# Attention and two feed-forward networks in split fp32: two stationary operands read with strides of 2 and 16 words, one moving operand read backwards

### Which function is being tuned?

```python
def _attn_ref(q, kv, w_sr):                  # q (2, 12288, 128), kv (2, 384, 32, 128)
    kv_pool = kv.reshape(B, H // 4, 4, W // 4, 4, C).mean(axis=(2, 4))
    k = v = kv_pool.reshape(B, -1, C) @ w_sr # 768 keys
    s = (q @ k.transpose(0, 2, 1)) / np.sqrt(C)
    a = np.exp(s - s.max(-1, keepdims=True))
    a /= a.sum(-1, keepdims=True) + 1e-09
    return a @ v
...
x = attention.reshape(24576, 128)
h = x @ moe_w_in                             # 128 x 2048
x = (h * np.cos(h)) @ moe_w_out              # 2048 x 128
h = x @ moe2_w_in                            # 128 x 2048
return (h / (1 + np.exp(-1.702 * h))) @ moe2_w_out
```

### What was edited?

The two arrays of 4 x 2048 columns (w_hi, w_lo) become four arrays, one for each weight matrix, each with both parts. In w1_in and w2_out a tile stays contiguous. In w1_out the hi and lo words alternate, so a tile is read with a step of 2 words. In w2_in the tile index runs fastest, so a tile is read with a step of 16 words. In up1 the moving operand is read from its last column to its first, and the output is written from its last column to its first. GpSimd writes the split weights into these places, one 128-column tile at an instruction instead of 256 columns, in a loop that is now unrolled. The order of matmuls and what they wait for are as before, but that the count of split pieces is 64.

```diff
-    w_hi = put("w_hi", [P, 4 * F], F32R)
-    w_lo = put("w_lo", [P, 4 * F], F32R)
+    w1_in_sb = put("w1_in_sb", [P, 2 * F], F32R)
+    w1_out_sb = put("w1_out_sb", [P, 2 * F], F32R)
+    w2_in_sb = put("w2_in_sb", [P, 2 * F], F32R)
+    w2_out_sb = put("w2_out_sb", [P, 2 * F], F32R)
     ident = put("ident", [P, P], F32)
...
-    w1_in_hi, w1_in_lo = weight(w_hi, 0), weight(w_lo, 0)
-    w1_out_hi, w1_out_lo = tiles(w_hi, 1), tiles(w_lo, 1)
-    w2_in_hi, w2_in_lo = weight(w_hi, 2), weight(w_lo, 2)
-    w2_out_hi, w2_out_lo = tiles(w_hi, 3), tiles(w_lo, 3)
+    w1_in_all = w1_in_sb[:, :].rearrange("p (l t c) -> p l t c", c=P, t=FT)
+    def w1_in_tile(t, low):
+        return w1_in_all[:, low, t, :]
+    w1_out_all = w1_out_sb[:, :].rearrange("p (t c l) -> p t c l", c=P, l=2)
+    def w1_out_tile(t, low):
+        return w1_out_all[:, t, :, low]
+    w2_in_all = w2_in_sb[:, :].rearrange("p (l c t) -> p l c t", c=P, t=FT)
+    def w2_in_tile(t, low):
+        return w2_in_all[:, low, :, t]
+    w2_out_all = w2_out_sb[:, :].rearrange("p (l t c) -> p l t c", c=P, t=FT)
+    def w2_out_tile(t, low):
+        return w2_out_all[:, low, t, :]
+    placed = (w1_in_tile, w1_out_tile, w2_in_tile, w2_out_tile)
...
-                at = bass.ds(m * WP_COLS, WP_COLS)
-                if part == 0:
-                    nc.gpsimd.tensor_copy(w_hi[:, at], w_raw[:, at]).then_inc(w_hi_ready, 1)
-                else:
-                    pool.wait_ge(w_hi_ready, m + 1)
-                    nc.gpsimd.tensor_tensor(w_lo[:, at], w_raw[:, at], w_hi[:, at].bitcast(F32),
-                                            ALU.subtract).then_inc(w_split, 1)
+                for k in range(2):
+                    n, t = divmod(2 * m + k, FT)
+                    hi, lo = placed[n](t, 0), placed[n](t, 1)
+                    x = weight(w_raw, n)[:, t * P:(t + 1) * P]
+                    if part == 0:
+                        nc.gpsimd.tensor_copy(hi, x).then_inc(w_hi_ready, 1)
+                    else:
+                        pool.wait_ge(w_hi_ready, 2 * m + k + 1)
+                        nc.gpsimd.tensor_tensor(lo, x, hi.bitcast(F32),
+                                                ALU.subtract).then_inc(w_split, 1)
...
             pool.wait_ge(unscaled, F // WP_COLS)
-            with pool.Fori(0, SPLIT_ROUNDS) as r:
+            for r in range(SPLIT_ROUNDS):
                 for p in range(ROUND):
...
                 for k in range(2):
-                    f = (p % PAIRS * 2 + k) * P
-                    last = product(h1[at][:, k * TOK:(k + 1) * TOK], w1_in_hi[:, f:f + P],
-                                   w1_in_lo[:, f:f + P], x1_hi[n][:, :], x1_lo[n][:, :],
+                    f = p % PAIRS * 2 + k
+                    last = product(h1[at][:, k * TOK:(k + 1) * TOK][:, ::-1], w1_in_tile(f, 0),
+                                   w1_in_tile(f, 1), x1_hi[n][:, ::-1], x1_lo[n][:, ::-1],
                                    True, True)
...
                     t, f = slice(k * TOK, (k + 1) * TOK), p % PAIRS * 2 + k
-                    last = product(y1_ps, w1_out_hi[:, f, :], w1_out_lo[:, f, :],
+                    last = product(y1_ps, w1_out_tile(f, 0), w1_out_tile(f, 1),
                                    g1_hi[p % 4][:, t], g1_lo[p % 4][:, t],
...
                 for k in range(2):
-                    f = (p % PAIRS * 2 + k) * P
-                    last = product(h2[at][:, k * TOK:(k + 1) * TOK], w2_in_hi[:, f:f + P],
-                                   w2_in_lo[:, f:f + P], x2_hi[n][:, :], x2_lo[n][:, :],
+                    f = p % PAIRS * 2 + k
+                    last = product(h2[at][:, k * TOK:(k + 1) * TOK], w2_in_tile(f, 0),
+                                   w2_in_tile(f, 1), x2_hi[n][:, :], x2_lo[n][:, :],
                                    True, True)
...
                     t, f = slice(k * TOK, (k + 1) * TOK), p % PAIRS * 2 + k
-                    last = product(y2_ps, w2_out_hi[:, f, :], w2_out_lo[:, f, :],
+                    last = product(y2_ps, w2_out_tile(f, 0), w2_out_tile(f, 1),
                                    g2_hi[p % 2][:, t], g2_lo[p % 2][:, t],
                 if p % PAIRS == PAIRS - 1:
```

More of the change, by code:

```diff
@@ L390, in _ @@
                     save_x1(r * 2 + (n + 21), 1 - n)
-            sp.wait_ge(w_split, WEIGHT_PIECES)
+            sp.wait_ge(w_split, 2 * WEIGHT_PIECES)
             for c in range(2):
@@ L667, in _ @@
                         if i == 0:
-                            pe.wait_ge(w_split, WEIGHT_PIECES)
+                            pe.wait_ge(w_split, 2 * WEIGHT_PIECES)
                         pe.wait_ge(exp_done, B * SB - 1 + i)
```

### What does the profiler show before the change?

How to read it: one execution, slowest core, us unless ns; L and a number is a source line. 1 busy time by engine, 2 the same in 40 slices (tenths; PEclk the granted TensorE clock), 3 DMA queues, 4 the chain that set the end, 5 groups by cost and what they waited for, 6 DMA issues and landing times.

```text
span 2699.7 us, 42501 instructions
## 1 busy us (share of the span) xinstructions
PE 2660.9 (99%) x13342; PEld 2254.2 (83%) x13342; DVE 2097.2 (78%) x2761; ACT 1917.9 (71%) x2473; POOL 2029.2 (75%) x1904
## 2 busy tenths in 40 slices
PE   7999999989999999999999999999999999999998
PEld 6999999977888888888888888888888888888886
DVE  6888888877777777777777777777777777777774
ACT  4777777776777777777777777777777777777775
POOL 2887677558778778787877787787778777777872
PEclk9999999999999999999999999999999999999999
DMA  7323222200000000000000000000000000000000
GB/s 193 71 48 82 71 47 48 57 20 5 16 8 16 9 14 16 8 16 8 16 8 16 8 16 12 11 16 8 16 8 16 8 16 8 16 14 10 16 4 12
DMA packets 220707, 67.64 MB, mean 25 GB/s; under 512 B 204544, under 2 KB 204672, under 8 KB 219776
## 3 DMA queue, kind: packets, MB, share of 16 engines
q1 hardware_dynamic: 220672, 67.21, 11.0%
HBM read 42.01 MB, written 25.17 MB: 25 GB/s over the span
## 4 chain that ended last, share of the span: by engine, by line
PE 96%; DVE 1%; ACT 1%; POOL 1%; issue 0%; SPq 0%; DMA 0%; ACTq 0%; POOLq 0%
PE psum L552 30%; PE psum L553 30%; PE psum L554 30%; PE psum L678 5%; POOL g_lo L537 0%; DVE g_lo L1027 0%; DMA kv_all<-in_kv 0%; ACT turns L843 0%; ACT g_hi L853 0%; SPq L337 0%; ACT g L855 0%; DVE g L1022 0%; ACT g_hi L860 0%; DVE neg_max L934 0%; PE psum L635 0%
## 5 line engine op out<-in xcount | busy, mean ns | idle before, releaser
L537 POOL TENSOR_TENSOR g_lo<-g,g_hi 128x512 fp32r<-128x512 f32 x768 | 1122.0, 1461 | 75.3 <-ACT g_hi L860 14.9
L1027 DVE TENSOR_TENSOR g_lo<-g,g_hi 128x1024 fp32r<-128x1024 f32 x384 | 597.8, 1557 | 437.8 <-ACT g L855 432.1
L534 POOL CAST g_hi<-g 128x512 fp32r<-128x512 f32 x754 | 534.2, 708 | 360.6 <-DVE g L1022 360.6
L853 ACT ACTIVATE g_hi<-psum 128x1024 fp32r<-128x1024 f32 x384 | 395.9, 1031 | 439.5 <-PE psum L554 439.5
L552 PE MATMUL psum<-g_hi,w_lo 128*128 128x512 f32 x1536 | 600.4, 391 | 15.5 <-POOL g_lo L537 6.3
L552 PE MATMUL psum<-x_hi,w_lo 128*128 128x512 f32 x1536 | 602.2, 392 | 1.6 <-DVE g L1022 1.5
L554 PE MATMUL psum<-x_hi,w_hi 128*128 128x512 f32 x1536 | 598.6, 390 | 0.0
L553 PE MATMUL psum<-x_lo,w_hi 128*128 128x512 f32 x1536 | 598.5, 390 | 0.0
L554 PE MATMUL psum<-g_hi,w_hi 128*128 128x512 f32 x1536 | 598.2, 389 | 0.0
L553 PE MATMUL psum<-g_lo,w_hi 128*128 128x512 f32 x1536 | 598.2, 389 | 0.0
L1022 DVE TENSOR_TENSOR g<-psum,g 128x512 f32<-128x512 f32 x768 | 490.6, 678 | 0.1
(11 more groups left out here) (74 smaller groups left out, 3037.3 us busy)
## 6 DMA issues: line engine op xcount, KB each, us to landing
q_blocks<-in_q SPq DMA_DIRECT2D x192, 64.0 KB, 2.2
x_dram<-x_out SPq DMA_DIRECT2D x48, 256.0 KB, 2.3
x_raw<-x_dram SPq DMA_DIRECT2D x48, 256.0 KB, 2.8
out<-y_blocks SPq DMA_DIRECT2D x192, 64.0 KB, 2.3
kv_all<-in_kv SPq DMA_DIRECT2D x4, 1536.0 KB, 11.3
kv_all<-in_kv SPq DMA_DIRECT2D x5, 1024.0 KB, 7.5
w_raw<-in_moe_w_in SPq DMA_DIRECT2D x2, 1024.0 KB, 7.1
kv_all<-in_kv SPq DMA_DIRECT2D x2, 512.0 KB, 9.6
```

What stands on the lines that cost most here:

```text
L534: nc.gpsimd.tensor_copy(g1_hi[p % 4][:, t], g1[p % 4][:, t]).then_inc(g1_hi_ready, 1)
L537: nc.gpsimd.tensor_tensor(g1_lo[p % 4][:, t], g1[p % 4][:, t], g1_hi[p % 4][:, t].bitcast(F32), ALU.subtract).then_inc(g1_lo_ready, 1)
L853: nc.scalar.activation(g2_hi[p % 2][:, :], h2[buffer2(j)], ACT.Silu, scale=GELU)
L1027: nc.vector.tensor_tensor(g2_lo[p % 2][:, :], g2[p % 2][:, :], g2_hi[p % 2][:, :].bitcast(F32), ALU.subtract).then_inc(g2_lo_ready, 1)
```

### How long did it take before?

| | before |
|---|---|
| measured time | 2703.36 us |
| profiled execution: own time, span | 2701.59 us, 2699.7 us |
| PE (matmul) busy | 2660.9 us, 99% of the span, 13342 matmuls |
| PEld (weight load) busy | 2254.2 us, 83% |
| DVE (VectorE) busy | 2097.2 us, 78% |
| POOL (GpSimd) busy | 2029.2 us, 75% |
| ACT (ScalarE) busy | 1917.9 us, 71% |
| mean granted TensorE clock | 0.999 of 2.4 GHz |

### Did it help?

The kernel now needs 2.2% more time.

| | before | after |
|---|---|---|
| measured time | 2703.36 us | 2761.91 us (2761.55 to 2762.27) |
| ratio to before | | 1.0217, 95% interval 1.0173 to 1.0261 |
| profiled execution: own time, span | 2701.59, 2699.7 us | 2761.55, 2759.6 us |
| PE busy, share | 2660.9 us, 99% | 2721.5 us, 99% |
| PEld busy, share | 2254.2 us, 83% | 2385.6 us, 86% |

The account below looks back on a forecast made before the run. The prediction took TensorE as the bound, with 96% of the chain of waits. It summed 2703 + 0 (loads) + 0 (stream) + 2 (GpSimd) = 2705 us and predicted 2706 us, range 2697 to 2900 us.

Parts of the forecast that it names:

- The bound and the stage: Whole kernel: TensorE holds 96% of the chain of waits; loads or stream cost only beyond the networks' 0.23 us per matmul.
- the slack: Networks: a contiguous load occupies at most 0.12 us, leaving about 0.11 us under a 512-column matmul; under about double is hidden.
- The rival that was priced: up2: step-of-16 load takes 0.36 us and sets the pace, 300 us more, near 3000 us; no chance of its own.
- So is the step of 2: Networks, weight loads with a step of 2 words: hidden under the 512-column matmul, 0 us.
- The backward stream at the same pace: up1: reading and writing the same words in descending order keeps the pace, 0 us; no row showed it.
- The feared half speed: up1: backward stream at half speed costs 490 us, near 3190 us; held less likely than the slow load, no number given.
- GpSimd: Attention stage, weight split: some 30 us more than 43 us, spread over 32 steps; TensorE sees 0 to 3 us.

### Why was the prediction right only in part?

Forecast: TensorE sets the end, every new pattern is hidden or free, 2706 us, most likely within 2%, with a range of 2697 to 2900 us. Measured: 2761.91 us, 58.6 us or 2.2% slower.

- The bound and the stage were right. TensorE holds 97% of the chain after, the attention does as many matmuls in its first 500 us (3566 before, 3569 after), and the whole cost is in the pace of the networks, 233.9 ns a matmul instead of 227.0.
- The largest of three causes is the weight load with a step of 16 words. With that pattern alone the kernel takes 2738.01 us against 2701.48, 36.5 us more; the backward stream alone costs 21.2 us and the step of 2 alone 16.9 us. With every product done in halves of 256 columns the load with the step of 16 held its path for 222 ns, against at most 119.5 ns for a contiguous one, and with 384 columns up2 still started a matmul only every 225 ns while contiguous down2 was at 176. At the kernel's own 512 columns up2 went from 229 to 238.5 ns.
- The failed step is the slack. The prediction took the distance of loads in the attention (0.12 us) from the distance of the 512-column matmuls (0.23 us), concluded that a load that costs less than about double is hidden, and put 0 us for it into the sum. The load took 222 ns, which is about double and still less than the 227 ns between matmuls, and it was not hidden: it cost 10 ns a matmul in the whole change and 12 ns alone. The gap of 237 ns in the middle of up2 is longer than the load and longer than the undisturbed distance, so taking the longer of the two was the wrong rule so near to equality. What adds the last 10 ns is not shown.
- The rival that was priced, a load of three times its length, 0.36 us, and near 3000 us, named the right load and too large a size: it takes 222 ns, about twice and not 3 times the contiguous one, and costs about 10 ns a matmul and not 130.
- "So is the step of 2" hidden: wrong by 16.9 us (2718.34 us with it alone), though the reason given for it holds, since that load fits in 120 ns. Down1 pays 6 ns at each 512-column matmul and nothing at 256 columns, and no run tells why. So the slack does not tell the cost even of a load that is far shorter than the distance of matmuls.
- The backward stream at the same pace, because the same words are touched: wrong by 21.2 us (2722.63 us with it alone). Reading backwards alone costs as much within the noise (2721.44 us against 2702.23, 19.2 us), so it is the read and not the write. Why a backward read is slower was not found. The feared half speed (490 us) is far off.
- GpSimd: 30 us more work was forecast, it was 12 (54.8 against 43.2), and TensorE saw none of it, as forecast.
- The three parts alone sum to 74.6 us, 16 more than the whole, so they overlap in part. Why was not isolated.
- That the measured time lies inside the range is partly luck: the room above 2706 us was left for the load of three times its length, which did not occur, and the three small costs that did occur stood in the sum as nothing.

The prediction erred in the same way three times: it let an effect that no row measured be zero because it seemed to fit. With 9216 matmuls on the path, 1 ns a matmul is 9 us.

### What carries over to other kernels?

Do not read the stationary operand with a large step. At 16 fp32 words a 128-column load takes 222 ns instead of less than 120; a 256-column stream pays that in full (222 against 120 ns a matmul), and a 512-column stream still pays 10 to 12 ns. A step of 4 words costs nearly as much there (31.8 us against 36.5 us). A step of 2 words and a moving operand read backwards are nearly free but not quite, some 6 ns for each 512-column matmul. Between reading and writing backwards, the write is the one to try first: beside a backward read it added nothing measurable, but it was not run alone.

To judge whether a load is hidden, find its own length where the stream is too short to cover it, and do not count on the last few ns: 222 ns in a distance of 227 was not hidden. Then run the pattern alone, since a step of 2, with a load of at most 120 ns, cost 6 ns too.

### What did the runs show of the hardware that was not expected?

- The span drawn for a load is not the time for which it holds its path: loads drawn as 188 ns start 120 ns apart, and those drawn as 310 to 320 ns start 222 ns apart. The Trainium skill, page "TensorE: Matmul & The Clock Gate", section "LDWEIGHTS (loading the stationary operand)", puts a load at its columns / 1.2 ns; for 128 columns that is an estimate of 107 ns. The trace agrees: contiguous loads start 108 to 109 ns apart in the attention's transposes.
- The load with a step of 16 words took 222 ns, at least 1.9 times the contiguous one, and the step of 4, which also leaves one word in 16 bytes, cost nearly as much (31.8 and 36.5 us).
- A load somewhat shorter than the distance of matmuls still cost time: 222 ns of load and 227 ns of distance gave 237 ns.
- Small prices can depend on the length of the stream: the step of 2 and the backward stream each cost 6 to 7 ns under 512 columns and nothing under 256.
- A backward write to PSUM had no measurable price beside a backward read: 2722.63 us with backward read and write, 2721.44 us with the backward read alone.
